# Where the first tiles of a second network are expanded: inside the first network's last block or behind it

### Which function is being tuned?

```python
def _moe_ref(x, w_in, w_out):            # first network: 384 -> 2048 -> 384
    h = np.maximum(x @ w_in, 0.0)
    return h * h @ w_out

def _moe2_ref(x, w_in, w_out, g_ln):     # second network: 384 -> 1024 -> 384
    h = x @ w_in
    e = np.exp(h - np.max(h, axis=-1, keepdims=True))
    sm = e / (np.sum(e, axis=-1, keepdims=True) + 1e-09)
    solu = h * sm
    mu = np.mean(solu, axis=-1, keepdims=True)
    var = np.mean((solu - mu) ** 2, axis=-1, keepdims=True)
    ln = (solu - mu) / np.sqrt(var + 1e-06) * g_ln
    return ln @ w_out
```

### What was edited?

The second network's tile 0 is expanded at step 10 of the last block and its tile 1 at step 13 (it was tile 0 at step 13, and tiles 1 and 2 behind the block). Maximum, exponent, product and statistics of a tile follow one step later, its variance two steps later; tile 0 is also normalised and turned three steps later. The split of the second network's weights begins behind step 6 instead of 8. Tile 0's expansion goes to PSUM banks 5 and 6, and tile 2's to 0 and 1. In the steps behind the block the parts done earlier are left out. `normal`, `variance`, `parameters` and `turn` hold what stood in `step`.

```diff
+BEGIN = (10, 13)
...
-        LN_BANK, OUT_BANKS, H2_BANKS = 2, [4, 7], [5, 0]
+        LN_BANK, OUT_BANKS, H2_BANKS = 2, [4, 7], [0, 5]
...
+        def h2_bank(t, par):
+            return H2_BANKS[1 if isinstance(t, int) and t == 0 else par]
...
-        W2_SLOT = 8
+        W2_SLOT = 6
...
 # GpSimd
             xs_lo(2, 0)
+            power(0, 0)
+            xs_lo(3, 1)
+            power(1, 1)
             pool.wait_ge(x2_bank_free, KT * (NB + 1))
...
 # ScalarE, block_of
-                    if not attention and f == FT1 - 2:
-                        exponent(0, 0)
-                        xs_hi(2, 0)
+                    if not attention and f - 1 in BEGIN:
+                        t = BEGIN.index(f - 1)
+                        exponent(t, t)
+                        xs_hi(t + 2, t)
+                    if not attention and f - 3 == BEGIN[0]:
+                        normal(0, 0)
...
 # ScalarE, step
-                if in_range(t, 1, NT - 3):
+                if in_range(t, 2, NT - 3):
                     hi(t - 1, 1 - par)
...
             block_of(NB - 1, False)
+            hi(0, 0)
             act.wait_ge(x2_bank_free, KT * (NB + 1))
...
 # VectorE, block_of
-                    if not attention and f == FT1 - 2:
-                        maximum(0, 0)
+                    if not attention and f - 1 in BEGIN:
+                        t = BEGIN.index(f - 1)
+                        maximum(t, t)
+                        times_h(t, t)
+                    if not attention and f - 2 in BEGIN:
+                        t = BEGIN.index(f - 2)
+                        variance(t, t)
+                    if not attention and f - 3 == BEGIN[0]:
+                        parameters(0, 0)
+                        turn(0, 0)
                 if attention:
                     xT_split(g + 1)
-                else:
-                    times_h(0, 0)
...
             block_of(NB - 1, False)
+            lo(0, 0)
             steps(dve, step)
...
 # TensorE
-                if isinstance(t, int) and t == 1:
+                if isinstance(t, int) and t == 2:
                     pe.wait_ge(g_lo_done, NB * FT1 + 1)
-                if not (isinstance(t, int) and t < 2):
+                elif not (isinstance(t, int) and t < 2):
                     pe.wait_ge(q_done, t - 1)
+                elif t == 1:
+                    pe.wait_ge(q_done, 1)
...
-                    if not attention and f == FT1 - 3:
-                        hidden2(0, 0)
+                    if not attention and f in BEGIN:
+                        hidden2(BEGIN.index(f), BEGIN.index(f))
                     project(g, f, weights)
...
             block_of(NB - 1, False)
-            hidden2(1, 1)
             hidden2(2, 0)
             steps(pe, step)
```

More of the change, by code:

```diff
@@ L278, in cols, with h2 @@
             return x[:, :, bass.ds(i * n, n)]
-        def h2(par):
-            return ps[:, H2_BANKS[par]:H2_BANKS[par] + 2].rearrange("p b n -> p (b n)")
+        def h2_bank(t, par):
+            return H2_BANKS[1 if isinstance(t, int) and t == 0 else par]
+        def h2(t, par):
+            return ps[:, h2_bank(t, par):h2_bank(t, par) + 2].rearrange("p b n -> p (b n)")
         lnT_psum = ps[:, LN_BANK:LN_BANK + 2].rearrange("p b n -> p (b n)")
         W2_CHUNKS = [(0, c * F2, F2) for c in range(KT)] + [(1, c * 2 * DM, 2 * DM) for c in range(FT2 // 2)]
-        W2_SLOT = 8
+        W2_SLOT = 6
         def load_w1(engine, n):
@@ L506, in step @@
             def step(t, par):
-                if in_range(t, 0, NT - 1):
+                if in_range(t, 2, NT - 1):
                     power(t, par)
-                if in_range(t + 3, 0, NT - 1):
+                if in_range(t, 1, NT - 4):
                     xs_lo(t + 3, 1 - par)
@@ L633, in exponent, with normal @@
                 act.wait_ge(max_done, t + 1)
-                nc.scalar.activation(soft[par], h2(par), ACT.Exp, bias=neg_max[:, par:par + 1],
+                nc.scalar.activation(soft[par], h2(t, par), ACT.Exp, bias=neg_max[:, par:par + 1],
                                      accum_out=esum[:, par:par + 1]).then_inc(exp_done, 1)
+            def normal(t, par):
+                act.wait_ge(ln_params, t + 1)
+                rows, to = soft[par], soft[par]
+                if in_range(t, 0, TURNED - 1):
+                    if not (isinstance(t, int) and t < 2):
+                        act.wait_ge(turned, t - 1)
+                    rows, to = by_feature(rows), by_quarter(ln_rows[par])
+                nc.scalar.activation(to, rows, ACT.Identity, bias=ln_bias[:, par:par + 1],
+                                     scale=ln_scale[:, par:par + 1]).then_inc(ln_done, 1)
             def hi(t, par):
@@ L657, in step @@
                     hi(t - 1, 1 - par)
[L658 to L661, removed]
-                        if not (isinstance(t, int) and t < 2):
[L663 to L667, removed]
+                if in_range(t, 1, NT - 1):
+                    normal(t, par)
+                if in_range(t, 1, NT - 2):
                     exponent(t + 1, 1 - par)
-                if in_range(t + 3, 0, NT - 1):
+                if in_range(t, 1, NT - 4):
                     xs_hi(t + 3, 1 - par)
@@ L842, in maximum @@
                 dve.wait_ge(h2_done, t + 1)
-                nc.vector.tensor_reduce(neg_max[:, par:par + 1], h2(par), AX_X, ALU.max, negate=True).then_inc(max_done, 1)
+                nc.vector.tensor_reduce(neg_max[:, par:par + 1], h2(t, par), AX_X, ALU.max, negate=True).then_inc(max_done, 1)
             def times_h(t, par):
                 dve.wait_ge(exp_done, t + 1)
-                nc.vector.tensor_tensor(soft[par], h2(par), soft[par], ALU.mult).then_inc(q_done, 1)
+                nc.vector.tensor_tensor(soft[par], h2(t, par), soft[par], ALU.mult).then_inc(q_done, 1)
                 dve.wait_ge(q_done, t + 1)
@@ L860, in lo, with variance @@
                     nc.vector.tensor_tensor(lnT_lo[par], lnT_psum, f32(lnT_hi[par]), ALU.subtract).then_inc(lnT_lo_done, 1)
-            def step(t, par):
+            def variance(t, par):
                 one = slice(par, par + 1)
                 base = SMALL * t + 2
[L865 to L876, removed]
@@ new lines, in variance @@
+                dve.wait_ge(dve_small, base)
+                nc.vector.tensor_scalar(rs[:, one], esum[:, one], EPS_SUM, None, ALU.add).then_inc(dve_small, 1)
+                nc.vector.bn_aggr(aggr[:, par], stats[:, par].rearrange("p (a b) -> p a b", a=2)).then_inc(dve_small, 1)
+                dve.wait_ge(dve_small, base + 2)
+                nc.vector.reciprocal(rs[:, one], rs[:, one]).then_inc(dve_small, 1)
+                dve.wait_ge(dve_small, base + 3)
+                nc.vector.scalar_tensor_tensor(out=var2[:, par, 0:1], in0=aggr[:, par, 1:2], scalar=rs[:, one],
+                                               in1=rs[:, one], op0=ALU.mult, op1=ALU.mult).then_inc(dve_small, 1)
@@ new lines, in variance, with parameters @@
+                dve.wait_ge(dve_small, base + 4)
+                nc.vector.tensor_scalar(var2[:, par, 1:2], var2[:, par, 0:1], EPS_VAR, None, ALU.add).then_inc(
+                    var_ready, 1)
+            def parameters(t, par):
+                one = slice(par, par + 1)
+                base = SMALL * t + 2
+                dve.wait_ge(rstd_ready, t + 1)
+                if not (isinstance(t, int) and t < 2):
+                    dve.wait_ge(ln_done, t - 1)
+                nc.vector.tensor_tensor(ln_scale[:, one], rs[:, one], rstd[:, one], ALU.mult).then_inc(dve_small, 1)
+                dve.wait_ge(dve_small, base + 5)
+                nc.vector.scalar_tensor_tensor(out=ln_bias[:, one], in0=aggr[:, par, 0:1], scalar=-1.0,
+                                               in1=ln_scale[:, one], op0=ALU.mult, op1=ALU.mult).then_inc(ln_params, 1)
@@ L877, in step, with turn @@
+            def turn(t, par):
+                dve.wait_ge(ln_done, t + 1)
+                if not (isinstance(t, int) and t < 2):
+                    dve.wait_ge(turned_stored, (t - 1) * 16)
+                nc.vector.transpose(raw2[:, par], ln_rows[par]).then_inc(turned, 1)
+            def step(t, par):
                 if in_range(t, 2, NT - 1):
+                    variance(t, par)
+                if in_range(t, 3, NT - 1):
                     lo(t - 2, par)
[L879 to L886, removed]
@@ L887, in step @@
-                if in_range(t + 1, 0, NT - 1):
-                    maximum(t + 1, 1 - par)
[L889 to L894, removed]
+                if in_range(t, 1, NT - 1):
+                    parameters(t, par)
@@ L895, in step @@
+                if in_range(t, 1, NT - 2):
+                    maximum(t + 1, 1 - par)
+                if in_range(t, 1, TURNED - 1):
+                    turn(t, par)
+                if in_range(t, 1, NT - 2):
                     times_h(t + 1, 1 - par)
@@ L1094, in hidden2 @@
                         for half in range(2):
```

(2 more changed lines are left out.)

### What does the profiler show before the change?

The page is one execution under the profiler, slowest core; times in us unless marked ns, Lnnn a source line. Parts: engine busy times, 40 slices in busy tenths (PEclk is TensorE's granted clock), DMA queues, the critical chain, the costliest instruction groups (busy, mean ns, idle before and its releaser), DMA issues.

```text
span 696.0 us, 12833 instructions
## 1 busy us (share of the span) xinstructions
PE 684.4 (98%) x4630; PEld 578.5 (83%) x4630; DVE 452.0 (65%) x720; ACT 277.9 (40%) x442; POOL 198.4 (29%) x157
## 2 busy tenths in 40 slices
PE   7989999999999999999999999999989999999998
PEld 5778888888888888888888888888879999999998
DVE  6587776455546667454535534357688888888873
ACT  2543444323242324222333234344355444555553
POOL 8753433034403342144202201000123233222220
PEclk9999999999999999999999999999999999999999
DMA  8735652043302232233303311021144444444441
GB/s 198 215 80 164 159 143 80 13 112 104 92 0 79 79 93 65 52 95 90 79 0 84 89 37 58 1 63 58 41 153 150 169 143 157 163 151 143 143 144 45
DMA packets 62226, 69.37 MB, mean 100 GB/s; under 512 B 5872, under 2 KB 54128, under 8 KB 62192
## 3 DMA queue, kind: packets, MB, share of 16 engines
q1 hardware_dynamic: 60320, 63.99, 31.7%
q10 hardware_dynamic: 1872, 4.92, 2.6%
HBM read 48.70 MB, written 20.19 MB: 99 GB/s over the span
## 4 chain that ended last, share of the span: by engine, by line
PE 92%; DVE 3%; ACT 1%; SPq 1%; POOL 1%; issue 1%; DMA 1%; POOLq 0%
PE ps L953 18%; PE ps L955 17%; PE ps L954 17%; PE ps L1095 13%; PE ps L1140 9%; PE ps L1146 5%; PE ps L1030 3%; PE ps L970 2%; PE ps L1035 2%; PE ps L944 2%; PE ps L948 2%; PE ps L945 2%; PE ps L995 1%; DMA x2T<-rk 1%; PE ps L960 1%
## 5 line engine op out<-in xcount | busy, mean ns | idle before, releaser
L808 DVE SCALAR_TENSOR_TENSOR ps<-ps,relus 128x512 f32<-128x512 f32 x96 | 67.1, 699 | 166.9 <-ACT relus L588 166.9
L588 ACT ACTIVATE relus<-ps 128x512 f32<-128x512 f32 x96 | 57.4, 598 | 259.3 <-PE ps L955 252.8
L953 PE MATMUL ps<-xT_hi,win_hi 128*128 128x512 f32 x270 | 105.2, 390 | 1.0 <-DVE attn L754 1.0
L954 PE MATMUL ps<-xT_lo,win_hi 128*128 128x512 f32 x270 | 105.1, 389 | 0.0
L955 PE MATMUL ps<-xT_hi,win_lo 128*128 128x512 f32 x270 | 105.1, 389 | 0.0
L953 PE MATMUL ps<-g_hi,wout_hi 128*128 128x512 f32 x252 | 100.5, 399 | 0.0
L955 PE MATMUL ps<-g_hi,wout_lo 128*128 128x512 f32 x252 | 98.3, 390 | 0.0
L954 PE MATMUL ps<-g_lo,wout_hi 128*128 128x512 f32 x252 | 98.2, 390 | 0.0
L1095 PE MATMUL ps<-win_hi,xs 128*128 128x512 f32 x288 | 81.5, 392 | 0.0
L469 POOL TENSOR_TENSOR rkT<-rkT,decay 112x1024 f32<-112x1024 f32 x20 | 53.8, 2690 | 94.8 <-DMA rkT<-rk 94.8
L499 POOL TENSOR_TENSOR xs<-x2T,xs 128x384 fp32r<-128x384 f32 x24 | 24.3, 1016 | 171.7 <-ACT xs L630 171.7
(11 more groups left out here) (162 smaller groups left out, 1178.9 us busy)
## 6 DMA issues: line engine op xcount, KB each, us to landing
ln_turned<-rkT SPq DMA_DIRECT2D x22, 512.0 KB, 2.7
rkT<-rk SPq DMA_DIRECT2D x44, 192.0 KB, 3.3
rkv<-tok SPq DMA_DIRECT2D x20, 288.0 KB, 3.9
rkv<-tok SPq DMA_DIRECT2D x40, 144.0 KB, 3.8
xT_hi<-ln_turned SPq DMA_DIRECT2D x44, 128.0 KB, 2.6
xT_lo<-ln_turned SPq DMA_DIRECT2D x44, 128.0 KB, 2.7
out<-rkv SPq DMA_DIRECT2D x24, 192.0 KB, 2.6
x_heads<-y_heads SPq DMA_DIRECT2D x40, 96.0 KB, 2.9
```

Of the source, the lines that this page charges most:

```text
L588: nc.scalar.activation(relu, ps[:, HB0 + f % 2], ACT.Relu).then_inc(relu_done, 1)
L808: nc.vector.scalar_tensor_tensor(out=square, in0=square, scalar=0.0, in1=relu, op0=ALU.max, op1=ALU.mult).then_inc(square_done, 1)
L953: nc.tensor.matmul(out_ap, w_hi, x_hi, start=first, stop=False)
L954: nc.tensor.matmul(out_ap, w_hi, x_lo, start=False, stop=False)
```

### What were the times without the change?

| | |
|---|---|
| time, median of 3 | 698.96 us (698.59 to 699.45) |
| profiled execution: its own time, and its span | 697.85 us, 696.0 us |
| TensorE (PE) busy | 684.4 us, 98% |
| VectorE (DVE) busy | 452.0 us, 65% |
| ScalarE (ACT) busy | 277.9 us, 40% |
| GpSimd (POOL) busy | 198.4 us, 29% |
| share of TensorE in the chain that ended last | 92% |

### What was predicted before the run?

TensorE was taken to bound the kernel on both sides of the change, waiting only at the seam. Removing 3.4 us of waits and charging 0.2 us inside the block gave -3.2 us, or 695.8 us, range 694.9 to 697.3.

### Faster or slower?

Change in run time: -0.65%.

| | before | with the change |
|---|---|---|
| median | 698.78 us (698.33 to 699.45, 4) | 694.14 us (693.99 to 695.0, 4) |
| profiled execution: time, span | 697.85, 696.0 us | 695.0, 693.3 us |
| TensorE busy | 684.4 us | 684.1 us |

The ratio is 0.9935, 95% interval 0.9918 to 0.9953: 4.5 us less, 3.3 to 5.7.

A forecast was written before the change was run, and what follows sets the result against it.

The forecast's parts named there:

- tile 0's result split about 4 us before TensorE asks for it: At the seam: tile 0, expanded three products sooner, is back from HBM and split about 4 us before TensorE needs it.
- All three waits should go: 3.4 us: At the seam: TensorE's waits of 2.6, 0.4 and 0.4 us all vanish, a gain of 3.4 us.
- The 0.2 us charged for the work inside the block: In the last block: tile work added on VectorE and ScalarE between activations costs 0.2 us at the tightest places.
- the activations of the thirteenth and the last step: In the last block: the tightest places, each activation ready about half a microsecond early; 0.2 us charged for them.
- The strongest way to the other side: Last five products' activations late; three TensorE stalls of about 1.5 us, 4.5 against 3.4 gained: 700.1 us; slower given 0.06.

### Why the forecast had the right cause and too small a size

The main cause is as forecast. TensorE stood still three times at the seam, where the second network takes over, 2.6, 0.4 and 0.4 us, and the change removed all three. In one execution of each kernel, both with a granted clock of 1.00 in every stretch, the seam lost 3.52 us beyond the expansion that moved out of it; everything from the first network's first product to the end changed by 3.43 us, and no other stretch by more than 0.1 us. A second execution of the changed kernel has the same seam within 0.01 us. The forecast wanted tile 0's result split about 4 us before TensorE asks for it; it was split 4.7 us before.

Both halves of the change are needed. With tile 1's expansion left behind the block, a wait of 1.4 us returned in front of tile 1's output and the gain fell from 4.2 to 2.2 us. With tile 0 normalised and turned behind the block, TensorE waited 3.5 us and there was no gain at all (701.84 against 700.92 us). Moving work off the seam and starting tile 0's trip through HBM early each cover what the other leaves open. The third edit, the earlier weight split, brought nothing by itself (ratio 0.9996); that it makes room in the block is the intention, which no run tested.

The term of the sum that was mis-sized is the forecast's "All three waits should go: 3.4 us". It priced a wait at its own length; the change measured 4.5 us, and 4.2 when timed again. In most executions of the kernel before, the wait at the seam was followed by a lower TensorE clock: the mean granted clock of the span was 0.995 to 0.998 in 39 of 52 executions, and 0.999 or 1.0 in all 10 in which the changed kernel's clock was recorded. When only the wait was filled with matmuls that nothing reads, it was 0.999 or 1.0 in all 11. In a kernel that waits 3.5 us at the same place the trace shows the fall itself: a granted clock of 0.50 for nearly 7 us, and 16 output products that take 5.5 us. With that wait filled they took 3.1, and the seam of that kernel 2.6 us less. No execution of the kernel before with the lower clock was traced, so where the clock falls in it is concluded from the filled wait.

The Trainium skill, in "TensorE: Matmul & The Clock Gate", section "HAM oscillation — how this bites in real kernels", describes this: a wait lets the array fall back to half rate, and the work behind it starts cold. This case agrees, with a clock of 0.50 after a wait of 3.5 us. What it does not show is that every such wait ends so: the kernel before had the lower clock in three executions of four, while in the only two traces of its wait (2.6 us, and 2.8 with the weight split begun earlier) the clock stayed at 1.00. The waits of the untraced executions can have been longer.

What the clock is worth is less certain than that it falls. Within the kernel before, executions with the lower clock took on average 1.04 us more on one chip (700.93 against 699.88) and 1.07 us on the other (699.32 against 698.25); with only the weight split moved earlier there was no such difference (700.60 in nine against 700.57 in three). At 39 of 52 executions 1.05 us makes an estimate of 0.8 us, and 3.4 + 0.8 = 4.2 us stands beside the measured 4.5 (3.3 to 5.7) and 4.2 (2.9 to 5.6). Filling the wait measured 0.3 us, from 0.9 gained to 0.35 lost, so that 0.8 lies just inside. So the lower clock is shown, and that it goes with the wait; that it makes up the 1.1 us between the 3.5 of the trace and the 4.6 of the first medians is argued and stays open. Scatter of the start and of the first network's blocks is as large, and the first medians rest on four executions each.

The profile held a hint. The profiled execution took 697.85 us, below the lowest of the three timed ones (698.59), and its clock was 1.0 throughout: it was not a typical execution. The 3.4 us were read from it and subtracted from a median of others. Subtracted from its own time they give 694.45 us, close to the 694.14 measured.

The 0.2 us charged for the work inside the block were not spent. The forecast had the activations of the thirteenth and the last step ready about half a microsecond early; their tightest parts were 1.2 and 0.6 us early, so the last one was read rightly, and TensorE never stalled there. The strongest way to the other side, stalls of 1.5 us at three late activations, did not occur: between two activations the block took in a tile's maximum, exponent, product and statistics, 5.0 us with the waits. The 4.1 us of the expansion that feeds them put off TensorE's need for the next activation by nearly as much, and the 1.2 us by which the thirteenth was still early show that the step had the rest to spare.

### What carries over to other kernels?

Price a wait of the bounding engine at its length, and for TensorE ask as well what clock the work behind it ran at, in more than one execution: here the profile with a clock of 1.0 was the exception. When a dependent chain crosses a seam, start the chain early and keep other work for the bounding engine at the seam; here either alone left a wait of 1.4 or 3.5 us. Work went into the block for nothing because the matmuls that feed it (4.1 us) put off the next deadline by nearly as long as it takes (5.0 us), and the step had the rest to spare.

### What did the runs show that was not expected?

The length of the first network's blocks differs between executions of any of these kernels, and one race accounts for it in the traces. VectorE's predicated copy of the attention's diagonal, whose mask and data both lie in SBUF, stands still while GpSimd scales a tile that has just been loaded. In one execution of the changed kernel the two copies took 4.55 us, with two multiplies of GpSimd inside them (VectorE, then GpSimd):

```profile
249.13 4.55 DVE L779 COPY_PREDICATED attn<-places,ruk 128x512 f32<-128x512 int32 x2 [0.16 <-DVE ruk L761]
```

```profile
249.67 2.43 POOL L474 TENSOR_TENSOR rkT<-rkT,decay 112x1024 f32<-112x1024 f32 x1 [2.91 <-DMA rkT<-rk]
252.06 1.01 POOL L445 TENSOR_TENSOR rkv<-rkv,u_all 128x384 f32<-128x384 f32 x1
```

In another execution of it the load landed a little later against the copies, and they took 1.38 us:

```profile
248.15 1.38 DVE L779 COPY_PREDICATED attn<-places,ruk 128x512 f32<-128x512 int32 x2 [0.16 <-DVE ruk L761]
```

```profile
248.93 2.83 POOL L474 TENSOR_TENSOR rkT<-rkT,decay 112x1024 f32<-112x1024 f32 x1 [3.15 <-DMA rkT<-rk]
```

There is a middle case too, in which the copies came through ahead of GpSimd's second multiply:

```profile
217.97 3.58 DVE L779 COPY_PREDICATED attn<-places,ruk 128x512 f32<-128x512 int32 x2 [0.16 <-DVE ruk L761]
```

The race is won or lost by some tenths of a microsecond, between the issue of the copies and the landing of the load. Five pairs of 3.58 us in the trace of the kernel before held TensorE up nowhere. Behind each pair of about 4.55 us it waited for the low part (total us, times, longest us; in this order the changed kernel timed again, tile 1 expanded behind the block, tile 0 turned behind it, the earlier split alone):

```profile
PE ps L986 <- DVE g_lo L827: 2.7, 6, 0.5
```

```profile
PE ps L984 <- DVE g_lo L825: 1.8, 4, 0.4
```

```profile
PE ps L981 <- DVE g_lo L824: 2.2, 5, 0.5
```

```profile
PE ps L953 <- DVE g_lo L812: 2.3, 5, 0.5
```

These four traces, all from one chip, have six, four, five and five such pairs, and their blocks are 4.27, 2.95, 3.48 and 3.55 us longer than in the four traces that have none (453.98 us, or 458.06 where tile 1's expansion is in them): 0.70 to 0.74 us for each pair. This scatter is as large as the differences that the timings were to settle. The changed kernel had six pairs and the kernel with only the earlier split five, on the same chip, so nothing here says that the change gains by fewer of them; whether the race also makes the 2 us between the two chips on which the kernel before was timed (700.92 and 698.93 us) is not shown.

The Trainium skill, in "SBUF — State Buffer", section "SBUF: two separate sides", says that a VectorE operation with two SBUF inputs and a GpSimd operation that reads SBUF exclude each other for a whole instruction. The copies shown here agree; those of the same size that read their data from PSUM took 747 and 748 ns on average in the two executions of the changed kernel.
